# First loads, the product of w_out and w_gate, and the place of block 1's attention

**Profiler page.** The page is one execution under the profiler, slowest core; times in us unless marked ns, Lnnn a source line. Parts: engine busy times, 40 slices in busy tenths (PEclk is TensorE's granted clock), DMA queues, the critical chain, the costliest instruction groups (busy, mean ns, idle before and its releaser), DMA issues.

```text
span 947.1 us, 16202 instructions
## 1 busy us (share of the span) xinstructions
PE 883.6 (93%) x6093; PEld 794.5 (84%) x6093; DVE 491.6 (52%) x1268; ACT 374.0 (39%) x826; POOL 229.1 (24%) x224
## 2 busy tenths in 40 slices
PE   2798999999999999999999999999895999999995
PEld 2677888878888888888888888888794999999994
DVE  6523565765576565453677788877821222222220
ACT  3423345444555554353223233232222444544431
POOL 7600000000000000121000000000003677777841
PEclk9755899999999999999999999999996999999998
DMA  9523444444455532554463364344232445555510
GB/s 220 156 63 73 114 130 133 133 114 137 134 143 138 140 107 80 196 201 141 127 190 99 113 182 134 86 126 122 89 109 75 127 158 182 151 181 171 162 59 26
DMA packets 80214, 123.66 MB, mean 131 GB/s; under 512 B 32912, under 2 KB 57488, under 8 KB 80144
## 3 DMA queue, kind: packets, MB, share of 16 engines
q1 hardware_dynamic: 63872, 72.97, 28.6%
q0 software_dynamic: 10560, 42.48, 12.4%
q10 hardware_dynamic: 5712, 7.28, 3.0%
HBM read 83.37 MB, written 34.60 MB: 125 GB/s over the span
## 4 chain that ended last, share of the span: by engine, by line
PE 84%; DVE 8%; ACT 2%; issue 2%; DMA 1%; POOL 1%; SPq 1%; ACTq 0%; POOLq 0%; DVEq 0%
PE ps_h L1317 13%; PE ps_h L1319 12%; PE ps_h L1318 12%; PE ps_y L1290 5%; PE ps_heads L1263 5%; PE ps_heads L1317 3%; PE ps_heads L1319 3%; PE ps_heads L1318 3%; PE ps_gate L1351 3%; PE ps_k L1414 3%; PE ps_k L1270 2%; PE ps_gate L1317 2%; PE ps_u L1317 2%; PE ps_gate L1319 2%; PE ps_gate L1318 2%; PE ps_u L1319 2%
## 5 line engine op out<-in xcount | busy, mean ns | idle before, releaser
L1317 PE MATMUL ps_h<-x_hi,w_hi 128*128 128x384 f32 x576 | 205.9, 358 | 6.9 <-DVE x_lo L989 5.7
L1319 PE MATMUL ps_h<-x_hi,w_lo 128*128 128x384 f32 x576 | 195.3, 339 | 0.0
L1318 PE MATMUL ps_h<-x_lo,w_hi 128*128 128x384 f32 x576 | 194.8, 338 | 0.0
L828 ACT ACTIVATE g_hi<-qk 128x384 fp32r<-128x384 f32 x128 | 67.1, 525 | 174.8 <-PE ps_h L1319 93.6
L994 DVE TENSOR_TENSOR w_raw<-ps_h,w_raw 128x384 f32<-128x384 f32 x128 | 71.2, 556 | 124.1 <-ACT w_raw L795 123.7
L632 POOL DMA_DIRECT2D g_kept<-w_raw x64 | 34.8, 543 | 374.1 <-DVE w_raw L994 374.1
L1317 PEld LDWEIGHTS ps_h<-x_hi,w_hi 128*128 128x128 f32 x576 | 109.5, 190 | 15.4 <-issue 8.5
L1318 PEld LDWEIGHTS ps_h<-x_lo,w_hi 128*128 128x128 f32 x576 | 109.9, 191 | 0.0
L1319 PEld LDWEIGHTS ps_h<-x_hi,w_lo 128*128 128x128 f32 x576 | 109.4, 190 | 0.0
L682 POOL TENSOR_TENSOR w_lo<-w_raw,w_hi 128x1536 fp32r<-128x1536 f32 x28 | 98.0, 3512 | 41.0 <-ACT w_hi L866 40.9
L795 ACT ACTIVATE w_raw<-ps_h 128x384 f32<-128x384 f32 x128 | 62.4, 487 | 97.9 <-PE ps_h L1319 97.9
(11 more groups left out here) (192 smaller groups left out, 1773.0 us busy)
## 6 DMA issues: line engine op xcount, KB each, us to landing
g_kept<-w_raw POOLq DMA_DIRECT2D x64, 384.0 KB, 2.8
qk<-g_kept SPq DMA_DIRECT2D x64, 384.0 KB, 3.3
w_raw<-w SPq DMA_DIRECT2D x32, 768.0 KB, 4.5
qk<-qkf SPq DMA_DIRECT2D x64, 144.0 KB, 3.1
qk<-qkf SPq DMA_DIRECT2D x64, 72.0 KB, 2.2
vals<-v SPq DMA_DIRECT2D x64, 72.0 KB, 3.9
x_rows<-cum_rel POOLq DMA_DIRECT2D x24, 192.0 KB, 4.1
w_raw<-w_in POOLq DMA_DIRECT2D x4, 768.0 KB, 6.3
```

Source lines behind the costliest of these rows:

```text
L828: nc.scalar.activation(g_hi[:, n % GB, :], g_raw[:, slot, n % 2 * BLK:(n % 2 + 1) * BLK], ACT.Copy)\
L1317: nc.tensor.matmul(to, a_hi, b_hi, start=start, stop=False)
L1318: nc.tensor.matmul(to, a_hi, b_lo, start=False, stop=False)
L1319: last = nc.tensor.matmul(to, a_lo, b_hi, start=False, stop=stop)
```

**Starting point.**

- time, median of 3 runs: 951.29 us (951.11 to 952.54)
- the profiled execution: 948.87 us, span 947.1 us
- busy over the span: PE 93%, DVE 52%, ACT 39%, POOL 24%
- TensorE's granted clock, mean: 0.951
- granted clock, 28-32, 32-36, 36-40 us: 1.00, 0.90, 0.50
- granted clock, 96-100, 100-104 us: 0.50, 1.00
- PE busy, 40-50, 50-60, 60-70, 70-80 us: 9.04, 9.42, 8.84, 8.70 us
- PE waits in 0-100 us: first scaled keys; copied tiles of w_out: 15.3 us; 6.8 us
- in a step with two tiles, the gate products of the one and the other: 1.08 and 1.45 us

**Computes.**

```python
def _attn_ref(q, k, v, f_logit):            # B, H, S, D = 4, 8, 768, 48
    f = 1.0 / (1.0 + np.exp(-f_logit))
    state = np.zeros((B, H, D, D)); y = np.zeros_like(q)
    for t in range(S):
        state = f[:, :, t, :, None] * state + np.einsum('bhd,bhe->bhde', k[:, :, t], v[:, :, t])
        y[:, :, t] = np.einsum('bhd,bhde->bhe', q[:, :, t], state)
    return y

def _moe_ref(x, w_in, w_out):               # 3072 x 384, 384 x 2048, 2048 x 384
    h = x @ w_in
    return np.maximum(0.01 * h, h) @ w_out

def _moe2_ref(x, w_gate, w1, w2):           # 8 experts, d_ff 1024, 384 tokens each
    logits = x @ w_gate
    # tokens go to experts in the order of the sorted logits, each expert taking N // E
    # out[mask_e] = relu(x[mask_e] @ w1[e]) @ w2[e]
```

**Modification.**

- The zeroing of the pad rows of `qk` is split: DVE zeroes pairs 0 and 1, GpSimd pairs 2 and 3. The gate logits' loads of pairs 2 and 3 are issued by ACT, all others by SP in a new order. GpSimd's first two loads of w_in wait until the keys of pairs 0 and 1 have landed.
- w_out times w_gate: the transposed tiles, four at a time, are the moving operand (128 columns) and w_gate, padded to 32 columns, is stationary, in four column groups; four transposes by TensorE turn the result, with a copy by ACT before and by DVE after. There are five slots for the turned tiles and four for w_out, and the tiles begin in step 3 of block 0 (`TURNS`) instead of step 5. SP issues the loads of w_out.
- The three steps of block 1 leave the opening; block 1's twelve steps stand beside ups 0 to 11, one each. Later blocks' attention starts 2 slots before its old base instead of 3 (`AHEAD`), and `OUT_SLOT` moves from 98 to 102.

```diff
--- before.py
+++ after.py
@@ -65,8 +65,11 @@
 BIG, HUGE = 1.0e30, 1.0e33
 GATE_COLS = 32
 GATE_LAG = 2
-WIN = 3
-OUT_SLOT = 98
+WIN = 4
+OUT_SLOT = 102
+AHEAD = 2
+TURN_SLOTS = 5
+TURNS = {3: 1, 4: 1, 5: 2, 6: 2, 7: 2, 8: 2, 9: 2, 10: 2, 11: 2}
 FIRST_PIECE = 40
 FIRST_LOADS = (14, 16, 30, 34)
 
@@ -94,7 +97,7 @@
         step_f = sb("step_f", [HP, PAIRS, CB])
         end_log = sb("end_log", [HP, PAIRS, 1])
         restart = sb("restart", [HP, BLK], BF16)
-        out_tile = sb("out_tile", [P, WIN, DM])
+        out_tile = sb("out_tile", [P, WIN - 1, DM])
         vals = sb("vals", [P, PAIRS, CB, PV])
         scores = sb("scores", [P, 2, 2, P])
         k_rows = sb("k_rows", [P, 2, HP])
@@ -113,7 +116,7 @@
         turned = sb("turned", [P, 2, BLK])
         gate_out = sb("gate_out", [P, FT, GATE_COLS])
         join = sb("join", [P, EXPERTS])
-        gate_w = sb("gate_w", [P, KT, EXPERTS])
+        gate_w = sb("gate_w", [P, KT, GATE_COLS])
         ident = sb("ident", [P, P])
         causal = sb("causal", [P, P])
         pair_mask = sb("pair_mask", [HP, 2 * HD])
@@ -197,7 +200,11 @@
         y_area = ps_y[0:2 * HD, 0:P]
         update_area = ps_u[0:HP, 0:2 * HD]
         key_area = ps_k[:, 0:HP]
-        gated_area = ps_gate[:, 0:FT * EXPERTS]
+        gate_flat = gate_out[:].rearrange("p f e -> p (f e)")
+        gated_flat = turned[:].rearrange("p i n -> p (i n)")[:, 0:FT * GATE_COLS]
+        out_slots = [out_tile[:, i, :] for i in range(WIN - 1)] + [gate_flat[:, 0:DM]]
+        turn_slots = [turned[:, i, :] for i in range(2)] + \
+            [xT[:, 1].rearrange("p k n -> p (k n)")[:, i * DM:(i + 1) * DM] for i in range(TURN_SLOTS - 2)]
         join_area = ps_gate[:, 0:ST * EXPERTS]
 
         f_in = [sem(f"f_in{i}") for i in range(PAIRS)]
@@ -206,8 +213,9 @@
         wraw_in = [sem(f"wraw_in{i}") for i in range(2)]
         out_tile_in = [sem(f"out_tile_in{i}") for i in range(WIN)]
         gate_in = sem("gate_in")
-        gates_zeroed = sem("gates_zeroed")
-        zeroed = sem("zeroed")
+        gates_zeroed = [sem(f"gates_zeroed{i}") for i in range(2)]
+        zeroed = [sem(f"zeroed{i}") for i in range(2)]
+        gate_w_zeroed = sem("gate_w_zeroed")
         consts = sem("consts")
         mask_zeroed = sem("mask_zeroed")
         const_steps = sem("const_steps")
@@ -235,7 +243,8 @@
         up_done = sem("up_done")
         leak_ready = sem("leak_ready")
         g_ready = sem("g_ready")
-        gate_out_zeroed = sem("gate_out_zeroed")
+        gated_copied = sem("gated_copied")
+        gated_turned = sem("gated_turned")
         g_stored = [sem(f"g_stored{i}") for i in range(PAIR_SLOTS)]
         out_turned = sem("out_turned")
         out_copied = sem("out_copied")
@@ -349,30 +358,33 @@
             for m in (2, 3):
                 yield "logs", m
             beside = {1: [("cumulate", 2)], 2: [("factors", 2)], 3: [("cumulate", 3), ("scale", 2)],
-                      4: [("factors", 3)], 5: [("scale", 3), ("logs", 4)], 6: [("cumulate", 4)],
-                      7: [("factors", 4), ("logs", 5)], 8: [("scale", 4), ("cumulate", 5)], 9: [("factors", 5)],
-                      10: [("scale", 5)], 11: [("logs", 6)]}
+                      4: [("factors", 3)], 5: [("scale", 3)]}
+            f = 0
             for n in range(STEPS):
                 yield "score", n
                 if n > 0:
                     yield from settle(n - 1)
                 for what in beside.get(n, ()):
                     yield what
-                for f in range(max(2 * n - 10, 0), max(2 * n - 8, 0)):
+                for _ in range(TURNS.get(n, 0)):
                     yield "turn_out", f
+                    if f % 4 == 0 and f > 0:
+                        yield "gate_out", f // 4 - 1
+                    f += 1
             yield from settle(STEPS - 1)
+            yield "logs", 4
+            yield "logs", 5
+            yield "gate_out", FT // 4 - 1
+            yield "turn_gates", 0
             yield "split", 0, 0
-            for n in range(STEPS, STEPS + 3):
-                yield "score", n
-                if n > STEPS:
-                    yield from settle(n - 1)
-                yield "turn_out", FT - 2 + n - STEPS
-            yield "cumulate", 6
+            yield "cumulate", 4
             yield "split", 0, 1
-            yield "factors", 6
+            yield "cumulate", 5
+            yield "factors", 4
             yield "split", 0, 2
-            yield "logs", 7
-            yield "scale", 6
+            yield "scale", 4
+            yield "factors", 5
+            yield "scale", 5
 
         def schedule():
 
@@ -381,15 +393,14 @@
             at = {}
             for n in range(STEPS, ALL_STEPS):
                 t, i = divmod(n, STEPS)
-                at.setdefault((t - 1) * PACE - 3 + i * PACE // STEPS, []).append(n)
+                at.setdefault(i if t == 1 else (t - 1) * PACE - AHEAD + i * PACE // STEPS, []).append(n)
             first = {n // (2 * CB): slot for slot, ns in at.items() for n in ns if n % (2 * CB) == 0}
             beside = {}
-            for m in range(7, NB * PAIRS):
-                start = first[m // 2] - (4 if m % 2 else 8)
+            for m in range(6, NB * PAIRS):
+                start = first[m // 2] - (4 if m % 2 else 8) if m > 7 else m - 5
                 for i, what in enumerate(("logs", "cumulate", "factors", "scale")):
-                    if m > 7 or what != "logs":
-                        beside.setdefault(start + i, []).append((what, m))
-            waiting = STEPS + 2
+                    beside.setdefault(start + i, []).append((what, m))
+            waiting = None
             for slot in range(NB * FT):
                 t, j = divmod(slot, FT)
                 if slot + 5 < NB * FT and slot > 0:
@@ -402,7 +413,8 @@
                     yield "join", slot // FT - 1
                 for n in at.get(slot, ()):
                     yield "score", n
-                    yield from settle(waiting)
+                    if waiting is not None:
+                        yield from settle(waiting)
                     waiting = n
                 if slot not in at and waiting is not None and waiting == ALL_STEPS - 1:
                     yield from settle(waiting)
@@ -492,50 +504,82 @@
             turn(EXPERTS - 2, 0, True, EXPERTS // 2 - 1)
             turn(EXPERTS - 1, 1, False, EXPERTS // 2 - 1)
 
+        def gates_at(m, h):
+
+            return qk[64 * h:64 * h + HD, m % PAIRS, 2, :]
+
+        def gates_of(m, h):
+
+            t, hp = divmod(m, PAIRS)
+            at = 2 * SEQ + t % 2 * BLK
+            return qkf[t // 2 * PAIRS + hp].rearrange("(h d) n -> h d n", h=2)[h][:, at:at + BLK]
+
         block = ctx.enter_context(nc.Block())
 
         @block.sync
         def _(sp):
-            sp.dma_start(gate_w[:], w_gate.rearrange("(k p) e -> p k e", p=P)).then_inc(gate_in, 16)
-
             def load_gates(m):
                 t, hp = divmod(m, PAIRS)
+                if t == 0:
+                    sp.wait_ge(gates_zeroed[hp // 2], 1)
 
                 reached(sp, exp_done, m - PAIRS + 1)
-                if t == 0:
-                    sp.wait_ge(gates_zeroed, 1)
-                src = qkf[t // 2 * PAIRS + hp].rearrange("(h d) n -> h d n", h=2)
-                at = 2 * SEQ + t % 2 * BLK
                 for h in range(2):
-                    sp.dma_start(qk[64 * h:64 * h + HD, hp, 2, :], src[h][:, at:at + BLK]).then_inc(f_in[hp], 16)
-
-            def load(m):
+                    sp.dma_start(gates_at(m, h), gates_of(m, h)).then_inc(f_in[hp], 16)
+
+            def load_keys(m):
                 t, hp = divmod(m, PAIRS)
                 if t > 0:
 
                     sp.wait_ge(y_done, last_step(m - PAIRS) + 1)
                 else:
-                    sp.wait_ge(zeroed, 1)
+                    sp.wait_ge(zeroed[hp // 2], 1)
                 src = qkf[t // 2 * PAIRS + hp].rearrange("(h d) (a n) -> h d a n", h=2, a=3)
                 at = slice(t % 2 * BLK, (t % 2 + 1) * BLK)
                 for h in range(2):
                     sp.dma_start(qk[64 * h:64 * h + HD, hp, 0:2, :], src[h][:, 0:2, at]).then_inc(qk_in[hp], 16)
+
+            def load_values(m):
+                t, hp = divmod(m, PAIRS)
                 vsrc = v[t // 2 * PAIRS + hp].rearrange("p (c h d) -> p c h d", c=CH, h=2)
                 vdst = vals[:, hp].rearrange("p c (h d) -> p c h d", d=HD)
                 for h in range(2):
                     sp.dma_start(vdst[:, :, 2 * h], vsrc[:, t % 2 * CB:(t % 2 + 1) * CB, h]).then_inc(v_in[hp], 16)
 
-            for group in range(2):
-                for m in (2 * group, 2 * group + 1):
-                    load_gates(m)
-                for m in (2 * group, 2 * group + 1):
-                    load(m)
-            for f in range(WIN):
-                sp.dma_start(out_tile[:, f, :], w_out[f * P:(f + 1) * P, :]).then_inc(out_tile_in[f], 16)
+            def load_out_tile(f):
+
```

(122 more changed lines are left out.)

**Forecast.** It took loads and scaled keys to bound the opening, then TensorE at clock 0.50 from about 36 us to the ups' end; 2.5 + 12 + 8 - 4.5 = 18 us saved gave 932.5 us, range 923 to 942.

**Outcome.** New time over old: 0.9667, so faster.

The changed kernel takes 919.24 us (median of 4, 918.75 to 920.47) against 951.2 us before; the ratio is 0.9667 (95% interval 0.9649 to 0.9685), so about 32 us are gone. The profiled execution took 919.11 us, with a span of 917.4 us; the profiled one before took 948.87 us, less than its median, so the two spans differ by 29.7 us and not by 32.

What follows compares the result with a forecast made beforehand.

Steps and rivals of the forecast that it cites:

- an earlier start: Opening: fewer pads zeroed first and no weight loads competing with the first keys bring the first matmul 2.5 us earlier.
- the stretch ahead of the first up: From 78.84 to 94.64 us: 15.8 us become 7.5 us of waiting for copy, shipment and splits, so 8 saved.
- block 1's three steps: Moved among the ups at full clock, up to 1.5 us each with keys: 4.5 us given back.
- 5.5 us a step, 12 us over seven steps: Block 0's steps with two w_out tiles: 7.3 us falls to 5.5 through cheaper products and no wait, saving 12.
- a little more: Beyond the sum of 18 us: perhaps a small unsized gain from work done before the clock falls near 34 us.
- 0.1 to 0.2 us a record: New gate products of w_out: estimated price per record, so a step's twelve records cost 1.2 to 2.4 us.
- The way to slower: Among the ups: attention keeps the clock at 0.50 for twelve slots, about 2 us more each, 955 us; slower had chance 0.03.

**Why the prediction was wrong in its size.**

The forecast was 932.5 us: 2.5 us from an earlier start, 12 from cheaper products in the steps with tiles of w_out, 8 from the stretch ahead of the first up, less 4.5 for block 1's three steps, which then stand among the ups. Measured are 919.24 us against 951.2. The direction held; the term of the steps with tiles was mis-sized, mostly by the clock.

- **The main cause of the gain is TensorE's clock, with the cheaper products second.** Before, TensorE was busy 8.7 to 10 of every 10 us between 40 and 90 us and yet at the half level, with products that stream 8 columns strewn through every step. The change streams wider products, four tiles' worth at a time, and from 30 to 110 us the mean granted clock goes from 0.59 to 0.91, that is from 66 to 14 us at the half level. Two runs on the kernel before show that the arrangement and the width of the products move the clock and the time: with the products of two tiles put together, same records and same columns, it took 929.9 us in place of 949.1, at a clock of 0.87; with 80 columns streamed in each product in place of 8, it took 938.9 us in place of 950.8, at 0.79. For the changed kernel the shares are an estimate from its timeline. Between the first matmul and block 0's last settle 24.1 us are saved. Attention and transposes, the same instructions, take 8.5 us less (37.1 to 28.6), and of the 12.3 us that the product records save, 1.3 to 6.3 are the clock's, depending on whether it is counted after the new form or before it: 10 to 15 us for the clock, 6 to 11 for the form, 3.3 for waits.
- **The failed step: "5.5 us a step, 12 us over seven steps."** It priced the attention and the transposes of a step at the half clock (2.7 and 1.5 us), because the trace of before had it there, and only cut the products and the wait. Measured are 3.1 us for a full-speed step with twice the products and 2.2 for one without, and 24.1 us saved from the first matmul to block 0's last settle. Of the 12 us too few, 8.5 are attention and transposes and 4 the products. The clock was in the forecast as a fixed state of the stretch, with "a little more" from its fall near 34 us; it should have been a result of what the change does to the stretch. The Trainium skill, in TensorE: Matmul & The Clock Gate, section "Why this matters for your kernels", advises to keep TensorE busy without gaps to hold the full clock. This trace does not agree that this is enough: from 80 to 90 us the kernel before had 10.00 of 10 us busy at 0.50. It does not speak against the advice either: in the changed kernel the clock fell 1.4 us behind a wait of 2.8 us (at 25.7 us) and within waits of 3.7 and 5.6 us (at 39.3 and 56.4 us). Waits are not all of it, for with the products of two tiles put together it fell at 40.9 us, with no wait over 1.2 us behind its first matmul.
- **The products were overpriced too.** 0.1 to 0.2 us a record was taken from the gate products of the ups (0.11). In four column groups with 128 columns, 24 records took 0.79 us at full clock, 0.033 each, and 1.44 at half, 0.06 each. The same page of the Trainium skill, in the same section, says that small outputs placed in distinct column groups run concurrently; the trace agrees: the second and third record start within 0.02 us of the first, which lasts 0.42. With the old form put back in the changed kernel it took 926.2 us, so the form is worth about 7 us.
- **The start** was underpriced at its place and less so at the end: the first matmul came 4.7 us earlier, not 2.5. With the old loads of q and k put back the kernel took 922.2 us, 3 us more: the second scores came 6.2 us later there and the first up 3.6. The difference is in TensorE's waits for tiles of w_out, 2.1 us with the old loads and 4.7 with the new.
- **The stretch ahead of the first up** saved 4.1 us, not 8. The wait for copy and shipment was foreseen; not foreseen was that DVE has the copy of the gate product and, between the splits, twice 1.7 us of preparation of pairs 4 and 5, so that TensorE stands still until 61.72 us. That this order is what costs the 4 us is read from the trace and not tested by itself. With 3.2 us given back behind the first up, the move of block 1's steps brings nothing that shows: with them back in the opening the kernel took 919.0 us.
- **The way to slower**, that attention among the ups would hold the clock at the half level for twelve of them (955 us), did not come: the clock was back at 1.00 about 5 us after the first up (66.7 us), as it was before (100 us), with an attention step already between the first two ups.

What stays open: why grouped or wider products let the clock rise. The share of the clock was isolated by runs on the kernel before only. In the changed kernel the old form of the products, the old places of block 1's steps and the old loads cost 7, 0 and 3 us when put back singly, and 17 together, which the intervals of some 4 us do not set apart from their sum; the arrangement of the tiles that is left then gives 15 us.

**What to carry to other kernels.**

When TensorE looks busy but the granted clock is 0.50, time may be had without taking work away, as it was in this kernel: look for records that stream few columns, put them together or turn the product round so that the long side moves, and read the clock of the stretch and the length of equal records afterwards. Before pricing a change, ask what it does to the clock of its stretch, and price the other work there at both levels. Work that is moved to fill one wait should be weighed against the wait that it leaves behind.

**What the runs showed of the hardware.**

- The order of identical records alone moved the mean granted clock in 30 to 110 us from 0.59 to 0.87 and the time by 17 to 19 us.
- TensorE busy for 10.00 of 10 us (80 to 90 us, before) stood at a granted clock of 0.50.
- Streaming ten times the columns in 96 records made a kernel about 12 us faster: six records took 1.45 us with 8 columns and 1.57 with 80 at the half clock, and 0.90 with 80 at full.
- A 128-column record in one of four column groups took 0.033 us of TensorE's time at full clock, against 0.115 for a record with 128 stationary and 8 moving columns (six in 0.69 us).
- The granted clock is not the whole story. From the first matmul (10.60 us) to 18.9 us the changed kernel's records were as long as at the half level (four of scores in 0.80 us, later 0.49), at a granted clock of 1.00. And four of the fourteen runs of the kernel before that ran beside the experiments have a mean granted clock of 0.973 to 0.985, the others 0.946 to 0.956, in the same time (946.8 to 952.8 against 946.4 to 952.9 us). So the lengths of equal records carry the reading here, and the mean clock only beside them.
